# The second phase's output product, from three rounded float32r products to plain float32 on column halves

## The edit

The maximum is copied by ScalarE into one float32 tile `m_sb`, and VectorE's subtraction `split_m` goes. `w_out2` is loaded straight into the float32 tile `w2_sb` by six DMAs, with no rounding on GpSimd. The three matmuls of a block product become two plain float32 matmuls: the first takes the first 64 columns of the stationary block and writes partitions 0 to 63 of the accumulator, the second the other 64 columns and partitions 64 to 127; both stream all 512 outputs. Two filler tiles hold the places of the low parts.

```diff
+            def whole(ps, w, x, start, stop):
+
+                for c in range(2):
+                    mm = pe.matmul(ps[D * c:D * c + D], w[:, D * c:D * c + D], x, start=start, stop=stop,
+                                   skip_group_check=True)
+                return mm
...
                     if t == 0:
-                        pe.wait_ge(weight_split, N1 + MB)
+                        pe.wait_ge(w2_loaded, 16 * MB)
                     for m in range(MB):
                         if pair[0] == 0:
-                            pe.wait_ge(m_split, MB * t + m + 1)
+                            pe.wait_ge(m_done, MB * t + m + 1)
                         for b in pair:
                             tok = slice(P * b, P * b + P)
-                            mm = product(out_ps[b], m_hi[:, m, tok], m_lo[:, m, tok],
-                                         w2_hi[:, m], w2_lo[:, m], m == 0, m == MB - 1)
+                            mm = whole(out_ps[b], m_sb[:, m, tok], w2_sb[:, m], m == 0, m == MB - 1)
...
-                    mm = product(ps[:, 0:HALF], m_hi[:, m, tok], m_lo[:, m, tok],
-                                 w2_hi[:, m, cols], w2_lo[:, m, cols], m == 0, m == MB - 1)
+                    mm = whole(ps[:, 0:HALF], m_sb[:, m, tok], w2_sb[:, m, cols], m == 0, m == MB - 1)
...
-                nc.scalar.copy(m_hi[:, m], best[p % 2][:, m % 2]).then_inc(m_hi_done, 1)
+                nc.scalar.copy(m_sb[:, m], best[p % 2][:, m % 2]).then_inc(m_done, 1)
...
-                if j == 0 and q_ > 0:
-                    split_m(t, 2 * p - 2)
-                    split_m(t, 2 * p - 1)
...
-                split_m(t, MB - 2)
-                split_m(t, MB - 1)
```

More of the change, by code:

```diff
@@ L128, in build @@
         best0 = sb("best0", [P, 2, TOK], into=ph2)
[L129 to L132, removed]
+        m_sb = sb("m_sb", [P, MB, TOK], into=ph2)
+        sb("fill_m", [P, MB, TOK], into=ph2)
+        w2_sb = sb("w2_sb", [P, MB, TOK], into=ph2)
+        sb("fill_w", [P, MB, TOK], into=ph2)
         sb("skew_b", [P, 80], into=ph2)
@@ L227, in build @@
         left_maxed = sem("left_maxed")
-        m_hi_done = sem("m_hi_done")
-        m_split = sem("m_split")
+        m_done = sem("m_done")
+        w2_loaded = sem("w2_loaded")
         out_ready = sem("out_ready")
@@ L232, in build @@
         out_stored = [sem(f"out_stored{i}") for i in range(2)]
-        in_block = [(w_in[f], win_hi[:, f], win_lo[:, f], None, 0) for f in range(FB)]
-        out_block = [(w_out[f], wout_hi[:, f], wout_lo[:, f], None, 0) for f in range(FB)]
+        in_block = [(w_in[f], win_hi[:, f], win_lo[:, f]) for f in range(FB)]
+        out_block = [(w_out[f], wout_hi[:, f], wout_lo[:, f]) for f in range(FB)]
         blocks = in_block[0:2]
@@ L243, in build @@
         N1 = len(blocks)
-        for i in range(MB):
-            blocks.append((w_out2[i], w2_hi[:, i], w2_lo[:, i], prod_done[0], 4))
         def combo_at(t, f):
@@ L416, in _ @@
             store_y(NT - 1, range(KT - 1))
-            for i in range(N1, N1 + RAW):
-                load_weights(i)
             for t in range(NT):
@@ L431, in _ @@
                             sp.wait_ge(y_stored[i], 16 * Y_SLOT.count(i) * NT)
-                        for i in range(N1 + RAW, len(blocks)):
-                            load_weights(i)
+                        for i in range(MB):
+                            sp.dma_start(w2_sb[:, i], w_out2[i]).then_inc(w2_loaded, 16)
                 for b in range(TB if t < NT - 1 else TB - 1):
@@ L450, in _ @@
                 .then_inc(ident_made, 1)
-            for i, (_, hi, lo, freed, count) in enumerate(blocks):
-                if count:
-                    pool.wait_ge(freed, count)
+            for i, (_, hi, lo) in enumerate(blocks):
                 if i == 1:
@@ L1115, in _ @@
             tile(NT - 1, 0, False, True, False)
[L1116 to L1119, removed]
             def max_c21(t, q_):
@@ L1139, in quad @@
                     if p == 2:
-                        dve.wait_ge(m_hi_done, MB * t + 2)
+                        dve.wait_ge(m_done, MB * t + 2)
                     elif t > 0:
-                        dve.wait_ge(m_hi_done, MB * (t - 1) + (6, 4)[p])
+                        dve.wait_ge(m_done, MB * (t - 1) + (6, 4)[p])
                 else:
```

## What the kernel has to compute

```python
# x: 4608 x 512 from the attention
h = x @ w_in                                   # 512 -> 2048
g = np.maximum(h, 0.0) + np.log1p(np.exp(-np.abs(h)))
x = g @ w_out                                  # 2048 -> 512
h = np.maximum(np.maximum(x @ w1, x @ w2), x @ w3)   # 512 -> 768, three times
return h @ w_out2                              # 768 -> 512: the product that is changed
```

## Baseline

| what | value |
|---|---|
| median of three runs | 1398.59 us |
| the profiled execution: its own time, and its span | 1397.03 us, 1395.2 us |
| TensorE matmul busy (PE) | 1378.4 us, 99% |
| weight load busy (PEld) | 1200.2 us, 86% |
| VectorE, ScalarE, GpSimd busy | 960.2, 735.6, 86.0 us |
| 840 to 1395 us: TensorE busy of 555.00 us | 552.67 us, granted clock 1.00 |
| the same stretch: VectorE, ScalarE busy | 288.98, 223.66 us |

### Profiler output for the unedited kernel

One profiled execution on the slowest core, in us unless ns is written; L12 is line 12 of the kernel. 1 busy time (PEld: TensorE's weight loads), 2 busy tenths in 40 slices (PEclk: granted clock), 3 DMA queues, 4 the chain that ended last, 5 costly groups with the idle time before them and its releaser, 6 DMA issues.

```text
span 1395.2 us, 25630 instructions
## 1 busy us (share of the span) xinstructions
PE 1378.4 (99%) x9860; PEld 1200.2 (86%) x9860; DVE 960.2 (69%) x1727; ACT 735.6 (53%) x1411; POOL 86.0 (6%) x82
## 2 busy tenths in 40 slices
PE   6999999999999999999999999999999999999999
PEld 5778888888888888888888888999999999999998
DVE  6787888888878888888887666745445464554633
ACT  5566565656565656565656665433443443334432
POOL 5860000000000000000000000300000000000000
PEclk9999999999999999999999999999999999999999
DMA  6522122112131221221211438744536354454532
GB/s 229 157 76 84 61 69 84 54 60 93 46 107 61 69 84 54 72 81 61 92 46 38 146 119 290 262 148 140 194 124 205 124 172 162 156 178 140 167 129 91
DMA packets 89834, 164.74 MB, mean 118 GB/s; under 512 B 9968, under 2 KB 10224, under 8 KB 89712
## 3 DMA queue, kind: packets, MB, share of 16 engines
q1 hardware_dynamic: 89424, 162.57, 34.9%
q10 hardware_dynamic: 288, 0.52, 0.1%
HBM read 127.66 MB, written 35.39 MB: 117 GB/s over the span
## 4 chain that ended last, share of the span: by engine, by line
PE 93%; DVE 4%; ACT 2%; issue 0%; DMA 0%
PE pair L468 21%; PE pair L469 21%; PE pair L470 21%; PE pair L576 9%; PE pair L578 9%; PE pair L579 9%; PE pair L521 1%; DVE gsum L1086 1%; PE pair L486 1%; DVE expo L1081 1%; DVE gsum L1089 1%; DVE probs L958 0%; ACT expo L790 0%; ACT gsum L795 0%; ACT g_hi L743 0%
## 5 line engine op out<-in xcount | busy, mean ns | idle before, releaser
L576 PE MATMUL pair<-t_hi,res_win 128*128 128x256 f32 x882 | 243.7, 276 | 0.0
L579 PE MATMUL pair<-t_lo,res_win 128*128 128x256 f32 x882 | 243.6, 276 | 0.0
L578 PE MATMUL pair<-t_hi,res_win 128*128 128x256 f32 x882 | 243.6, 276 | 0.0
L468 PE MATMUL pair<-x_hi,win_hi 128*128 128x512 f32 x576 | 228.7, 397 | 2.0 <-DVE gsum L1089 2.0
L468 PE MATMUL pair<-g_hi,wout_hi 128*128 128x512 f32 x576 | 224.5, 390 | 2.1 <-DVE g_lo L985 2.1
L470 PE MATMUL pair<-x_lo,win_hi 128*128 128x512 f32 x576 | 224.6, 390 | 0.0
L469 PE MATMUL pair<-x_hi,win_lo 128*128 128x512 f32 x576 | 224.5, 390 | 0.0
L469 PE MATMUL pair<-g_hi,wout_lo 128*128 128x512 f32 x576 | 224.1, 389 | 0.0
L470 PE MATMUL pair<-g_lo,wout_hi 128*128 128x512 f32 x576 | 224.1, 389 | 0.0
L743 ACT CAST g_hi<-gsum 128x512 fp32r<-128x512 f32 x144 | 89.4, 621 | 232.1 <-DVE gsum L1089 232.1
L576 PEld LDWEIGHTS pair<-t_hi,res_win 128*128 128x128 f32 x882 | 165.6, 188 | 0.5
(11 more groups left out here) (114 smaller groups left out, 2303.6 us busy)
## 6 DMA issues: line engine op xcount, KB each, us to landing
res_win<-w_scratch SPq DMA_DIRECT2D x273, 256.0 KB, 3.4
w_scratch<-combo SPq DMA_DIRECT2D x63, 256.0 KB, 2.0
y_scratch<-stage SPq DMA_DIRECT2D x36, 256.0 KB, 2.3
y_raw<-y_scratch SPq DMA_DIRECT2D x36, 256.0 KB, 3.7
out_dram<-stage SPq DMA_DIRECT2D x35, 256.0 KB, 2.0
q_sb<-q_dram SPq DMA_DIRECT2D x34, 256.0 KB, 2.9
v_sb<-v_dram SPq DMA_DIRECT2D x34, 256.0 KB, 3.6
k_sb<-k_dram SPq DMA_DIRECT2D x32, 256.0 KB, 3.2
```

Of the source, the lines that this page charges most:

```text
L468: pe.matmul(ps, w_hi, x_hi_, start=start, stop=False)
L576: pe.matmul(ps, hi, t_hi[:, i, kt], start=opens and kt == 0, stop=False, skip_group_check=True)
L578: pe.matmul(ps, lo, t_hi[:, i, kt], start=False, stop=False, skip_group_check=True)
L579: mm = pe.matmul(ps, hi, t_lo[:, i, kt], start=False, stop=kt == 1, skip_group_check=True)
```

## Measured

The edit cost 4.2% of the run time.

The changed kernel takes 1457.97 us (median; 1455.46 to 1459.92) against 1398.72 us before: a ratio of 1.0421, 95% interval 1.0401 to 1.0441, so 59 us slower. Its profiled execution has a span of 1456.8 us against 1395.2 us.

What follows compares the result with a forecast made beforehand. The prediction took TensorE to bound the second phase; to the time before it added 37 to 45 us for 216 block products and some 3 us for shape switches, giving 1441 us likeliest, range 1342 to 1460 us.

Steps and rivals of the forecast that it cites:

- Two records a matmul, each at half the rate; the halves side by side, 0.85 to 0.89 us.: Output product: each block product's two float32 matmuls take 0.17 to 0.21 us more than before, 37 to 45 us over 216.
- forecast 0.43 to 0.45 us: Output product: predicted streaming time of one 512-column float32 record, read from the attention's 64-column records.
- The attention's small records hide a faster rate (1349 us): Output product: a half's record takes 0.227 us, a block product 0.23 us less; chance of faster by over 0.2%: 0.23.
- the halves do not overlap (1620 us): Output product: four records in a row take 1.7 us a block product, time near 1620 us; given little chance.
- Switches of the array's shape, some 3 us.: Around each output product: changing the array's shape may add some 3 us in all.
- So only what the block product itself costs TensorE counts.: Second phase: with the chain 93% TensorE, only the block product's TensorE time, 0.68 us before, was taken to matter.
- The rounding and splitting run beside TensorE and give nothing.: Second phase: the dropped rounding and splitting run beside TensorE, so no gain was counted for them.

## Looking back

### Why the prediction was right on the direction and short by 17 us

The forecast was slower, 1441 us likeliest, 1342 to 1460 us as the range; measured were 1457.97 us, 59 us more than before. **The main cause is that a plain float32 matmul of 512 columns leaves two records on TensorE, 0.429 us each, 1.9 times the 0.227 us of a float32r matmul, so 3.8 float32r times against three for the split product: a block product of 512 outputs takes 0.865 us instead of 0.681, and the output product makes up 42 of the 61.6 us by which the profiled spans differ.** That the measured time lies inside the range is partly luck: the terms of the sum add up to 1447 us at most, and the range ended at 1460 us without a term for the 18 us that came from outside the product.

- *Two records a matmul, each at half the rate; the halves side by side, 0.85 to 0.89 us.* Right, and measured at 0.865 us, 0.858 of them within the stream: 0.184 us more on 216 block products is 40 us, where 37 to 45 had been forecast. The rate had been read from matmuls of 64 columns, by what a record lasts above the part that does not grow with the columns; it gives 0.445 us for 512 columns, and 0.429 were measured. The lower end of the forecast 0.43 to 0.45 us was not worked out from any row.
- *The attention's small records hide a faster rate (1349 us), or the halves do not overlap (1620 us).* Neither. With the product at full width, one matmul instead of two, a record lasts as long (592 ns, against 594 at half width) and a block product takes 0.858 us.
- *Switches of the array's shape, some 3 us.* Too small. With the full-width product the period of a tile is 0.68 us shorter, 6 us over nine tiles. The page "TensorEngine Tiling (Array Packing)" of the Trainium skill says, under "Tiling Modes", that a change of the tiling mode drains TensorE. The trace agrees: the first half-width matmul starts 0.21 us after the last quadrant matmul, where 0.12 is usual and 0.12 was measured at full width.
- *"So only what the block product itself costs TensorE counts."* This is the step that failed. Some 18 us came from elsewhere: 12 us from the spacing of the quadrants' matmuls in the later tiles, 4.2 us from the first tile's quadrants (the next item), and 1.6 us ahead of the second phase, no more than the spread of the runs. The quadrants' matmuls, unchanged in code, started 117.8 ns apart instead of 113.4. Before, each tile began with the wide spacing as well, and a wait of some 30 ns for ScalarE's copy in its first quadrant, after 24 matmuls, let the stream come out narrow within the next six; in the changed kernel it came out narrow for a few matmuls and was wide again after the next short wait, and stayed so to the tile's end. That float32 is not needed for this was shown from both sides: the kernel before, with one spare matmul over that wait in each tile, keeps the wide spacing and takes 1411.21 us (1.0090 times, 1.0073 to 1.0107); the changed kernel with short spare matmuls between the quadrants goes to 113 to 114 ns behind three of eight of them, and where it is narrow ahead of the float32 product it is narrow behind it too, up to that same wait, which there makes it wide. Why the stream has two spacings inside the engine, and what in a wait decides which one follows, is not shown by any run; nor was a changed kernel with the narrow spacing throughout made, so that the 12 us are a reading of the two traces.
- *Nothing was forecast for the loads.* The six loads of `w_out2` go out ahead of a quadrant's matrices in the first tile, and TensorE waits 2.4 us for those. After that wait and one further microsecond of matmuls the granted clock falls to half (0.50 from 901 to 902 us, which is 1.2 GHz; the quadrant matmuls start 0.21 us apart) for about 3.4 us, which lowers the mean of the last two stretches below, in the column ahead of the DMA share:

```profile
896.00:899.00 3.00, 0.77 (x7) 0.57 (x6) 1.88 (x4) 0.37 (x1) 0.00 (x0) 1.00 1.02 337
899.00:902.00 3.00, 2.87 (x17) 2.90 (x18) 0.42 (x1) 0.37 (x1) 0.00 (x0) 0.69 1.06 407
902.00:905.00 3.00, 3.00 (x22) 3.00 (x21) 0.42 (x1) 0.74 (x2) 0.00 (x0) 0.74 0.91 266
```

  The first tile's quadrants take 4.2 us more: 2.4 us are the wait, and most of the rest is the low clock. With the loads issued later the wait moved to the output product (2.6 us, with the granted clock at 1.00 behind it), and the kernel took 1456.69 us in a single run.
- *The rounding and splitting run beside TensorE and give nothing.* Right: VectorE's busy time fell from 960.2 to 924.6 us and GpSimd's from 86.0 to 72.5 us, and the chain stayed at 93 to 94% TensorE.

### What to carry to other kernels

Three float32r matmuls beat one plain float32 matmul of the same 512 columns (0.681 against 0.858 us), and cutting the float32 one into column halves that run side by side gives nothing back: the two halves together took as long as the one matmul of 128 columns. On a stream bound by TensorE, read the spacing of the matmuls that the change does not touch, start to start, before and after: 4 ns on each of some 3,000 were 12 us here. And where a short wait is moved or covered, look at the spacing behind it, since less waiting can cost more than it saves.

### What was not expected of the hardware

- A stream of float32r matmuls of 256 columns, each with a weight load, has two spacings, 113.4 and 117.8 ns, at a granted clock of 1.00 in both, and keeps one over hundreds of matmuls; the changes that were seen stand at short waits and where matmuls of another length come in, and the trace of before had both spacings. At 512 columns the spacing was 226.7 ns, but for the first dozen of an output product (225 to 236). The page "TensorE: Matmul & The Clock Gate" of the Trainium skill gives one spacing for an isolated matmul, under "Back-to-back issue gap": the columns at 2.4 GHz and 2.5 ns, by which an estimate for 256 columns is 109.2 ns; for streams with weight loads it gives about 131 ns at 512 columns. The measurement decides: 4 and 9 ns above the first here, and 96 ns above the second.
- One spare matmul of 0.1 us in each tile made the kernel before 12 us slower (1411.21 against 1399.72 us, measured beside it).
